# Last stage written out: 480 pairs in one straight program instead of a loop over blocks

## The edit

The constant that says how many blocks are written out goes from 6 to all 30, and the loops of ScalarE, VectorE, TensorE and GpSimd go. Each engine's program is then 480 pairs in sequence, every waited-for value is a constant, and the last block's special cases stand where they stood. The DMA queue's program keeps its loop. The instructions that compute, their order and their buffers are the same.

```diff
--- before.py
+++ after.py
@@ -557,9 +557,8 @@
                 return ctx.enter_context(nc.psum_tensor(name, shape, F32))
 
             BLOCK_PAIRS = BATCH * PAIRS
-            BLOCKS = 6
+            BLOCKS = J_BLOCKS
             PER = BLOCKS * BLOCK_PAIRS
-            ITERS = J_BLOCKS // BLOCKS
             LEAD_H, LEAD_E, DEEP, NUMS, SQUARES = 6, 4, 4, 8, 2
             HALF = JB // 2
             vin_s = sb("vin_s", [K1, SLOTS, JB, 2, BD])
@@ -659,16 +658,9 @@
                 pool.wait_ge(coef_ready, 1)
                 slopes(0, 0)
                 for q in range(PER):
-                    slopes((q + 1) // PER, (q + 1) % PER)
+                    if q + 1 < PER:
+                        slopes(0, q + 1)
                     dens(0, q)
-                with pool.Fori(1, ITERS - 1) as i:
-                    for q in range(PER):
-                        slopes(i + (q + 1) // PER, (q + 1) % PER)
-                        dens(i, q)
-                for q in range(PER):
-                    if q + 1 < PER:
-                        slopes(ITERS - 1, q + 1)
-                    dens(ITERS - 1, q)
 
             @block.scalar
             def _(act):
@@ -744,12 +736,7 @@
                         split_hi((blk + 1) * 2 + half, (q // BLOCK_PAIRS + 1) % SLOTS, half)
 
                 for q in range(PER):
-                    step(0, q, True, True)
-                with act.Fori(1, ITERS - 1) as i:
-                    for q in range(PER):
-                        step(i, q, True, True)
-                for q in range(PER):
-                    step(ITERS - 1, q, q < PER - BLOCK_PAIRS, q + LEAD_E < PER)
+                    step(0, q, q < PER - BLOCK_PAIRS, q + LEAD_E < PER)
                 c = J_BLOCKS * BATCH - 1
                 act.wait_ge(turned_o, c + 1)
                 act.wait_ge(stored[1], (J_BLOCKS - 1) * 16)
@@ -856,12 +843,7 @@
                         split_lo(nxt + SPLIT_LO.index(m), s, SPLIT_LO.index(m))
 
                 for q in range(PER):
-                    step(0, q, True, True)
-                with dve.Fori(1, ITERS - 1) as i:
-                    for q in range(PER):
-                        step(i, q, True, True)
-                for q in range(PER):
-                    step(ITERS - 1, q, q < PER - BLOCK_PAIRS, q + LEAD_E < PER)
+                    step(0, q, q < PER - BLOCK_PAIRS, q + LEAD_E < PER)
                 sums(J_BLOCKS * BATCH - 1)
 
             @block.tensor
@@ -957,12 +939,7 @@
                     hidden(0, q)
                 pe.wait_ge(w_scaled, 1)
                 for q in range(PER):
-                    step(0, q, True, True)
-                with pe.Fori(1, ITERS - 1) as i:
-                    for q in range(PER):
-                        step(i, q, True, True)
-                for q in range(PER):
-                    step(ITERS - 1, q, q < PER - BLOCK_PAIRS, q + LEAD_H < PER)
+                    step(0, q, q < PER - BLOCK_PAIRS, q + LEAD_H < PER)
                 turn_out(J_BLOCKS * BATCH - 1, lambda: pe.wait_ge(o_done, J_BLOCKS * BATCH - 1))
```

## The program it belongs to

```python
def _attn_ref(x, v, pos_emb, w1, w2):       # x, v: 2 x 12480 x 128
    h_filt = (np.maximum(pos_emb @ w1, 0.0) @ w2) * window
    u = x * v
    y = irfft(rfft(u, n=L, axis=1) * rfft(h_filt, n=L, axis=0)[None], n=L, axis=1)[:, :S, :]
    return x * y

def _moe_ref(x, w_in, w_out, a, b):         # x: 24960 x 128, w_in: 128 x 2048, w_out: 2048 x 128
    h = x @ w_in
    P = a[0] + a[1] * h + a[2] * h**2 + a[3] * h**3
    Q = 1.0 + np.abs(b[0]) * np.abs(h) + np.abs(b[1]) * h**2
    return (P / (Q + 1e-06)) @ w_out
```

## The kernel as it stood

| | us |
|---|---|
| median of 3 runs | 2089.32 (2088.35 to 2089.32) |
| the profiled execution, its own time | 2086.96 |
| its span | 2084.5 |
| PE busy, whole span | 1983.6 (95%) |
| POOL (GpSimd) busy | 1872.7 (90%) |
| DVE (VectorE) busy | 1826.2 (88%) |
| ACT (ScalarE) busy | 1825.9 (88%) |
| POOL, `den<-slope,mag`, 480 of 1973 ns | 947.0 |
| POOL, `slope<-mag,den_c`, 480 of 1040 ns | 499.1 |
| DMA queue of instructions (q8 and q14), 55 and 94 packets | 0.90 and 0.77 MB |

### Its profile

The page is one execution under the profiler, slowest core; times in us unless marked ns, Lnnn a source line. Parts: engine busy times, 40 slices in busy tenths (PEclk is TensorE's granted clock), DMA queues, the critical chain, the costliest instruction groups (busy, mean ns, idle before and its releaser), DMA issues. The chain is left out here.

```text
span 2084.5 us, 33029 instructions
## 1 busy us (share of the span) xinstructions
PE 1983.6 (95%) x8964; PEld 1466.1 (70%) x8964; DVE 1826.2 (88%) x2511; ACT 1825.9 (88%) x2671; POOL 1872.7 (90%) x1218
## 2 busy tenths in 40 slices
PE   7999799999969999999999999999999999999997
PEld 5777699999946666666666666666666666666664
DVE  5888688888859999999999989999899999999997
ACT  5888566666659999999999999999999999999998
POOL 4777588888839999999999999999999999999997
PEclk9999899999979999999999999999999999999999
DMA  7999876676540111111111111111111111111100
GB/s 202 307 309 310 229 176 174 176 182 169 140 108 21 44 33 32 32 32 33 32 32 32 37 33 33 33 32 48 35 43 32 32 33 32 32 32 32 33 13 13
DMA packets 66556, 176.34 MB, mean 85 GB/s; under 512 B 5191, under 2 KB 8975, under 8 KB 63519
## 3 DMA queue, kind: packets, MB, share of 16 engines
q1 hardware_dynamic: 66407, 174.67, 30.7%
HBM read 102.89 MB, written 71.76 MB: 84 GB/s over the span
## 5 line engine op out<-in xcount | busy, mean ns | idle before, releaser
L657 POOL TENSOR_TENSOR den<-slope,mag 128x832 f32<-128x832 f32 x480 | 947.0, 1973 | 0.0
L910 PE MATMUL acc_p<-g_s,w_out_k 128*128 128x416 f32 x1920 | 768.1, 522 | 48.8 <-DVE oT L830 22.9
L789 DVE SCALAR_TENSOR_TENSOR num<-square,level,h_p 128x832 f32<-128x832 f32 x480 | 517.6, 1078 | 82.3 <-ACT square L695 43.3
L649 POOL TENSOR_SCALAR slope<-mag,den_c 128x832 f32<-128x832 f32 x480 | 499.1, 1040 | 72.3 <-DVE mag L784 49.4
L910 PEld LDWEIGHTS acc_p<-g_s,w_out_k 128*128 128x128 f32 x1920 | 340.5, 189 | 296.0 <-issue 183.2
L822 DVE SCALAR_TENSOR_TENSOR g_s<-num,ratio,r_p 128x832 f32<-128x832 f32 x480 | 517.4, 1078 | 20.0 <-ACT r_p L711 4.6
L695 ACT ACTIVATE square<-h_p,centre 128x832 f32<-128x832 f32 x480 | 469.7, 979 | 41.7 <-DVE mag L784 24.2
L899 PE MATMUL h_p<-xy_hi,w_lo 128*128 128x416 f32 x960 | 460.5, 480 | 5.5 <-DVE num L789 2.8
L704 ACT ACTIVATE den<-den 128x832 f32<-128x832 f32 x480 | 442.4, 922 | 4.6 <-issue 2.9
L711 ACT ACTIVATE r_p<-den 128x832 f32<-128x832 f32 x480 | 428.2, 892 | 0.9 <-DVE g_s L822 0.7
L899 PE MATMUL h_p<-xy_lo,w_hi 128*128 128x416 f32 x960 | 338.5, 353 | 0.0
(11 more groups left out here) (79 smaller groups left out, 2792.8 us busy)
## 6 DMA issues: line engine op xcount, KB each, us to landing
bent<-bent_s SPq DMA_DIRECT2D x60, 576.0 KB, 5.8
bin_s<-bent SPq DMA_DIRECT2D x23, 1440.0 KB, 9.7
x_s<-in_x SPq DMA_DIRECT2D x59, 416.0 KB
vin_s<-back SPq DMA_DIRECT2D x29, 768.0 KB, 6.0
back<-back_s SPq DMA_DIRECT2D x23, 960.0 KB, 7.8
v_s<-in_v SPq DMA_DIRECT2D x30, 416.0 KB
out<-o_s SPq DMA_DIRECT2D x60, 208.0 KB
pos_s<-in_pos_emb SPq DMA_DIRECT2D x30, 88.0 KB
```

The source lines that it names most:

```text
L649: nc.gpsimd.tensor_scalar(slope[:, q % DEEP], mag[:, q % DEEP], den_c[:, 1:2], den_c[:, 0:1], ALU.mult, ALU.add).then_inc(slope_done, 1)
L657: nc.gpsimd.tensor_tensor(den[:, q % DEEP], slope[:, q % DEEP], mag[:, q % DEEP], ALU.mult).then_inc(den_done, 1)
L789: nc.vector.scalar_tensor_tensor(out=num[:, q % NUMS], in0=square[:, q % SQUARES], scalar=level[:], in1=h_p[:, q % 2, :, 0:TOK], op0=ALU.a ...
L910: mm = nc.tensor.matmul(acc_p[:, 0:TOK], w_out_k[:, ft], g_s[:, q % DEEP, t], start=(ft == 0), stop=(ft == FT - 1))
```

## A guess before measuring

GpSimd was taken to set the last stage's pace. All 5.1 us of the back edges plus half of the loop's 3.5 us made about 7 us won, ending at 2082 us, range 2076 to 2088.

## Timing with the edit

About level: a run takes 0.48% less time than it did.

| | before, us | changed, us |
|---|---|---|
| median | 2088.35 (5 runs, 2087.94 to 2089.32) | 2078.16 (5 runs, 2077.83 to 2078.99) |
| the profiled execution, its own time | 2086.96 | 2078.23 |
| its span | 2084.5 | 2076.4 |

The ratio is 0.9952, with a 95% interval of 0.9941 to 0.9963: 10.2 us faster by the medians, 8.7 us by the two profiled executions, because the profiled one of before was 1.4 us quicker than this median.

What follows compares the result with a forecast made beforehand.

Steps and rivals of the forecast that it cites:

- GpSimd sets the pace, TensorE waits for the chain around it: Last stage, 640 to 2084 us: GpSimd's den and slope passes fill 97.65 of 100 us; TensorE's matmuls cover about the same.
- Two holes near 1208 and 1499 us: Loop's two back edges in the last stage: ScalarE idles 1.46 and 1.45 us on issue, its jump probably restarting the stream.
- The jumps' term: Two stretches with a back edge, within 1000 to 1800 us: 394.9 us instead of 400, so 5.1 us won, all counted.
- the loop's steady pace: Loop against straight code, 1000 to 1800 us: 3.5 us, perhaps register-valued waits or which boundary steps fell in; half counted.
- The other side: Straight program brought in piecewise: 2.5 us holes elsewhere, six in all, about 2097 us; slower had a chance of 0.09.

## Looking back

### Why the prediction was right in direction and low in size

**What set the outcome.** The loop's two jumps back. At a jump each engine's queue stood still for 2.4 to 3.5 us, because the code at the loop's head, up to 2362 recorded instructions back, had to be fetched again: an instruction packet started 0.9 to 1.0 us after each branch taken. The stops of ScalarE, VectorE and TensorE overlap in time and cost 3.6 and 2.3 us of GpSimd's progress, 5.9 of the 8.9 us by which the kernel before fell behind in its last stage in the profiled executions. GpSimd's own stop comes 8 us earlier and left it busy throughout. That the stop is the cost, and not the jump, was shown by loops of a third of the length with 12 jumps: with all four engines looping the kernel took 2106.8 us, and only ScalarE, with 281 recorded instructions a turn, still stopped (2.4 to 2.6 us); with ScalarE alone written out and the other three still jumping twelve times each, it took 2081.6 us.

**GpSimd sets the pace, TensorE waits for the chain around it: right.** GpSimd's share was to rise from 0.958 and 0.962 in the stretches with a jump to the straight stretch's 0.9765, and came to 0.977 and 0.975.

**Two holes near 1208 and 1499 us, where a jump restarts the stream: right, but it is every engine's.** The branches were taken from 1199 to 1202 and from 1495 to 1497 us (GpSimd's at 1191 and 1486). The prediction named ScalarE's hole only. Kept on ScalarE alone, the six-block loop made 2084.2 us; kept on TensorE alone 2083.9 (in its profiled execution 2.2 us of that arose ahead of the loop); and taken from TensorE alone it won nothing (2089.3 against 2090.0). VectorE's stop alone was not measured. The profile lays such a stop to "issue" on ScalarE, and on TensorE where TensorE alone looped; in the kernel before, TensorE's and VectorE's look like waits for someone else, and GpSimd's leaves no gap. It is seen in the time from a queue's branch to the register instruction at the loop's head.

**The jumps' term, 5.1 us: nearly right.** It measured 5.9. The first was dearer than the second (3.6 against 2.3 us), and TensorE's granted clock fell behind it, to 1.2 GHz for 3.4 us. The same fall came at the second jump in the run with ScalarE alone looping, 3.2 against 1.8 us, and at the first in the run with twelve short turns, 3.3 against 1.8; a fall of 6.8 us went with 5.1 against 2.1 us where TensorE alone was written out. So 1.3 us of the 5.9 are probably the clock's answer to the hole. The prediction had no such term.

**The term that was mis-sized: the loop's steady pace.** I saw 3.5 us and counted half, 1.75, for fear that it was an accident of which steps fell into the stretch. It measured 3.0 us, and it isn't steady: 1.9 us of it are two waits of GpSimd for `mag` in each of the three turns, 0.3 us longer than in the straight kernel each. With TensorE alone looping they are as short as in straight code, with ScalarE alone looping 0.6 us are left of the 1.9, and with all but TensorE looping 1.8, so they come from ScalarE's and VectorE's or GpSimd's loops. In total the lag outside the jumps was 1.4 us with ScalarE alone looping, 0.5 with TensorE alone, 3.5 with all but TensorE. What in these loops makes it, the register sums ahead of the waits (297 on GpSimd and 345 on ScalarE in the stage before, none after) or something else, stays open: the run meant to isolate them, a loop with one turn, was compiled to constants, and no run removed them while the jumps stayed.

**The base.** 5.9 + 3.0 us make 8.9 us in the last stage. The kernel before had been 0.8 us ahead when the stage began, which leaves the 8.1 us between the two spans; the two executions' own times differ by 8.7. The prediction's sum, 5.1 + 3.5 = 8.6 us as the most to be won, was thus nearly right for the execution that it was read from. The medians lie 10.2 us apart. That execution, at 2086.96 us, was 2.4 us quicker than the 2089.3 us from which the gain was taken off. How often the clock falls at a jump may make this scatter: of 17 further executions of the kernel before on one chip, the nine with a mean granted clock of 0.989 took 2087.5 us and the eight with less 2089.0. That fits and is not shown. The measured 2078.2 us is inside the range, and the forecast 7 us was two thirds of the gain; of the 3.2 us missing, 1.25 are the steady term, 0.8 the jumps' and the rest this scatter.

**The other side, holes at other places of the straight program, did not come.** Straight code was fetched without a stop: 123 packets, fewer than before, and the longest wait of GpSimd between 900 and 1800 us is 0.6 us.

The Trainium skill, "Runtime: NRT & Kernel Launch", section Instruction fetch mechanics, says that fetching ahead is sequential and hidden, and that a taken branch whose target is outside the window that the engine holds stalls until the target's page is fetched. These traces agree: no stops in straight code, 2.4 to 3.6 us after long bodies, 0.2 to 0.3 us after short ones. Its window of 512 instructions for engines other than TensorE doesn't fit as a bound here, for ScalarE stopped with 281 recorded instructions a turn and GpSimd with 483, and the measured stops decide. If ScalarE, VectorE and GpSimd have one bound, these runs put it between 231 and 281 recorded instructions; for TensorE it lies between 792 and 2362.

### What to carry to other kernels

At a loop's end, compare the time from the branch to the queue's next register instruction for each engine: here it was about 0.3 us or less where the body was still held, and 2.4 us or more where it was fetched again. Then either write the loop out, or make the body so short on every engine that the gap falls to 0.3 us, since one engine that still stops costs most of what all do: 1.5 to 1.8 us a jump for TensorE or ScalarE alone against 2.3 for all four, where the clock held. Stops of several engines at the same jump overlap, so that removing one of them can win nothing. An engine whose queue runs ahead can hide its own stop, as GpSimd did. And a hole may drop TensorE's clock, which here cost 1.3 to 3.0 us on top.

### What the runs showed of the hardware that was not expected

- The stop after a jump is there or not, and is hardly longer for a longer body. ScalarE: 2.4 us with 825 recorded instructions, 2.4 to 2.6 with 281, about 0.2 with 63 or 128 (the loops of the first two stages). VectorE: 2.9 with 689, 0.3 with 231. GpSimd: 2.5 to 2.7 with 483, 0.3 with 163. TensorE: 3.4 to 3.6 with 2362, 0.27 with 792.
- A hole of 2.1 to 2.8 us in TensorE's work was at times followed by 3.4 or 6.8 us at 1.2 GHz, and at times not, and its length didn't decide: the clock fell after holes of 2.56 us (first jump of the kernel before), 2.19 (second jump, ScalarE alone looping), 2.23 (first of the short turns) and 2.79 (TensorE alone written out), and held after 2.68, 2.35, 2.38 and 2.64 at other jumps of the same runs, and after 2.11 and 2.40 with TensorE alone looping.
- The queue q8 carries TensorE's instructions, q14 mainly the others': with TensorE alone looping q8 had 55 packets and q14 72, and with TensorE alone written out 51 and 94. A packet has 16384 bytes on q8 and 8192 on q14.
